# Attention followed by two feed-forward layers on one core: the outputs of the first four head pairs kept in PSUM until they are rounded, with other orders of all five queues

## Chip, core and metric

The kernel runs on one core of a Trainium2 chip. The metric is the device time of one execution in microseconds (us), from the median of several runs. The engines are called PE (TensorE), DVE (VectorE), ACT (ScalarE), POOL (GpSimd) and SP (SyncE, which here only issues DMAs). Each has a queue of its own, worked through in program order; semaphores tie the queues together.

## The reference, cut to what matters

Three stages in a row, all in float32: attention over q, k, v of shape (2, 8, 576, 64), an exact one over a band of 7 positions plus one over keys, queries and values averaged by fours; then a feed-forward layer with an ELU; then four gated experts.

```python
q_d, k_d, v_d = means over 4 neighbouring positions
out_up = repeat(softmax(q_d k_d^T / 8) v_d, 4)          # pooled part
out_local = softmax(where(|i - j| < 4, q k^T / 8, -1e9)) v
x = transpose_to_tokens(out_up + out_local)             # (1152, 512)
h = x @ w_in                                            # (1152, 2048)
g = where(h > 0, h, exp(min(h, 0)) - 1)
x = g @ w_out
for e in range(4):
    out += p[:, e] * (relu(x @ w1[e]) @ w2[e])
```

## The kernel before, in words

**Pairs.** The 16 heads of the two batches are taken as eight pairs u = 0..7 of two heads (one per half of the 128 partitions). For a pair, PE turns q and k (`turn_q`, `turn_k`, six transposes each), ACT and DVE copy them out of PSUM (`copy_qT`, `take_kT`), DVE forms the pooled sums (`take_qTs`, `take_kTs`), PE computes three sets of scores (`score(u, j)`: j = 0 pooled, 1 and 2 the two parts of the band), DVE takes row maxima, ACT exponentials (`exponentiate`), DVE reciprocals of the sums, POOL normalises, PE turns the attention (`turn_attn`), ACT and DVE copy it (`copy_attnT`, `copy_attnT_p`), and `mix(u)` (L585) multiplies it with the values on PE into two PSUM banks, the pair's output banks.

**From a pair's output to x.** `copy_pooled` (L1017, ACT) copies the pooled part to o_pooled. `add_outputs` (L1400, DVE) adds it to the local part, in two halves of 288 tokens, into x_sum, a tile in SBUF. Then x is split in two rounded parts: ACT copies it to x_hi (`split_x` L1024), and DVE subtracts x_hi from x_sum to make x_lo (`split_x` L1412, the instruction at L1415). For the last of the first four pairs both are done by halves (`split_last_x`, L1029 and L1418, the instructions at L1034 and L1423). There is one x_sum, so `add_outputs` of a pair waits for x_lo of the pair before (L1403).

**The feed-forward product.** Each product is three matmuls (hi x hi, hi x lo, lo x hi). The first layer goes block by block of 512 hidden columns: 8 groups "up" of 12 matmuls, each of 288 tokens, an ELU by ACT and DVE (`elu_parts`, `elu_max` L1430, `elu_hi` L1061, `elu_lo` L1436), then 8 groups "down". There are four banks for the groups (`MOE_BANKS`, 4 to 7), so group 4 waits until group 0 has been through the ELU (`bank_free1`, L619). The weights are split like x: ACT makes wa_hi and wb_hi (`first_wa`, `split_wb`), POOL wa_lo and wb_lo (`first_wa_lo` L1885, `split_w` L1806).

**Order of the work.** The first four pairs (batch 0) run alone, in an order written out by hand for each queue: SP from L420, PE from L879, ACT from L1222, DVE from L1655, POOL from L1890. The banks of each pair in this stretch stand in tables (L85 to L89). As soon as x of a pair is split, its k-slice (128 of the 512 input columns) is multiplied for the first four groups of block 0 (`open_groups`, L659; the matmuls L668 to L670). After the last slice `mixed_block1(0, 4)` follows (L674): the scores of pair 4 (`mixed_scores`), then group 4 and the rest of block 0 (`group1`, the matmuls of `product`, L614 to L616). From there on the four pairs of batch 1 go beside the blocks of the first layer, in loops; then come blocks by batch 1 and the experts, with seven products in place of eight.

At the end of the hand-written stretch ACT's queue reads `split_last_x(0)`, `split_last_x(1)`, `copy_qT(4)`, four `split_wb`, and only then the ELU of group 0; DVE's reads `add_outputs(3)`, `split_last_x(0)`, `take_kTs(4)`, `take_qTs(4)`, `split_last_x(1)`, and then the ELU of group 0; POOL's reads `sum_v(4)` and four `split_wb`.

## Time and profile before

| | us |
|---|---|
| runs shown | 642.1, 637.08, 637.45 (median 637.45) |
| the profiled execution, own time | 642.95 |
| its span, first to last instruction | 641.1 |
| busy in the span: PE, DVE, ACT, POOL | 629.3, 359.4, 285.1, 323.7 |
| mean granted clock of PE, as a share of full speed | 0.995 |

All times of rows are us from the start of the span. A row of a timeline gives the start, the time it took, the engine, the line of the kernel, the operation, output and inputs, and a count where several in a row are merged; in brackets the idle time before it and what ended it. A row of the chain of waits gives start, length and what the chain ran through. A row of the stages gives, after the stretch, its length, then for PE, PE's weight loads, DVE, ACT and POOL the busy time and number of instructions, then the granted clock of PE, the share of the DMA engines' time and GB/s. PE can show an instruction as busy while others overlap it, so what counts there is the distance between starts. The full clock is 2.4 GHz, 0.50 of it is 1.2 GHz.

### The profile page before, as it was taken

The page shows a single profiled execution, that of the slowest core. Times are in us where ns is not written, and L with a number is a line of the kernel's source. Part 1 is how long each engine was busy: PE and PEld are TensorE (multiplying, and loading weights), DVE is VectorE, ACT ScalarE, POOL GpSimd, SP SyncE. Part 2 cuts the span into 40 slices and gives each one's busy share as a digit, 9 for nine tenths or more (in the row PEclk, how much of TensorE's full clock was granted, in tenths as well). Part 3 has the DMA queues.
Part 4 walks back from the last instruction along what each step waited for, and adds up shares of the span by engine and source line. Part 5 has one row for each costly group of instructions (what it writes and reads, how often), then busy time and mean ns, then how long its engine had stood idle before and what let it go on. Part 6 is the DMA issues. An engine that isn't in the chain of part 4 may idle for free.

```text
span 641.1 us, 13098 instructions
## 1 busy us (share of the span) xinstructions
PE 629.3 (98%) x4748; PEld 584.2 (91%) x4748; DVE 359.4 (56%) x792; ACT 285.1 (44%) x793; POOL 323.7 (50%) x284
## 2 busy tenths in 40 slices
PE   8978999999999999999999999999999999999998
PEld 5868999999999999999899899899899899889987
DVE  5896565646567787763454364365265355355352
ACT  5967384847468677543152052152152152142120
POOL 4781536454496999998147056065064164160110
PEclk9997999999999999999999999999999999999999
DMA  9992344241132223112022012011012021010012
GB/s 186 200 232 67 92 118 131 77 105 65 66 113 85 67 72 124 66 37 97 0 66 67 1 65 65 0 65 65 0 65 65 0 65 65 1 67 1 0 50 98
DMA packets 51635, 46.10 MB, mean 72 GB/s; under 512 B 31632, under 2 KB 34192, under 8 KB 51600
## 3 DMA queue, kind: packets, MB, share of 16 engines
q1 hardware_dynamic: 50416, 45.34, 24.5%
q10 hardware_dynamic: 1184, 0.30, 0.2%
q8 instruction: 21, 0.34, 0.2%
q14 instruction: 14, 0.11, 0.1%
HBM read 43.27 MB, written 2.36 MB: 71 GB/s over the span
## 4 chain that ended last, share of the span: by engine, by line
PE 96%; DVE 2%; ACT 1%; issue 1%; DVEq 0%; ACTq 0%
PE psum L614 17%; PE psum L616 16%; PE psum L615 16%; PE psum L695 11%; PE psum L697 11%; PE psum L693 11%; PE psum L764 2%; PE psum L766 2%; PE psum L765 2%; PE psum L521 1%; DVE x_lo L1415 1%; PE psum L488 1%; PE psum L604 1%; PE psum L496 1%; PE psum L575 1%
## 5 line engine op out<-in xcount | busy, mean ns | idle before, releaser
L1808 POOL TENSOR_TENSOR wb_lo<-wb_raw,wb_hi 128x512 fp32r<-128x512 f32 x64 | 81.9, 1292 | 183.0 <-ACT wb_hi L1044 183.0
L1610 DVE SCALAR_TENSOR_TENSOR o_acc<-psum,gate_now,o_acc 128x512 f32<-128x512 f32 (+1 forms) x73 | 54.3, 743 | 125.7 <-PE psum L616 125.4
L616 PE MATMUL psum<-wb_hi,h_lo 128*128 128x512 f32 (+1 forms) x292 | 113.0, 387 | 0.0
L615 PE MATMUL psum<-wb_lo,h_hi 128*128 128x512 f32 (+1 forms) x292 | 113.0, 387 | 0.0
L614 PE MATMUL psum<-wb_hi,h_hi 128*128 128x512 f32 (+1 forms) x292 | 112.7, 386 | 0.0
L1154 ACT ACTIVATE h_hi<-psum 128x320 fp32r<-128x320 f32 (+1 forms) x128 | 52.5, 411 | 86.6 <-PE psum L697 51.8
L1808 POOL TENSOR_TENSOR wa_lo<-wa_raw,wa_hi 128x512 fp32r<-128x512 f32 x60 | 77.4, 1314 | 16.5 <-ACT wa_hi L1085 16.5
L1160 ACT COPY sums<-psum 128x256 f32<-128x256 f32 (+1 forms) x32 | 12.8, 400 | 153.7 <-PE psum L697 153.7
L697 PE MATMUL psum<-x_hi,wa_lo 128*128 128x256 f32 (+2 forms) x228 | 67.4, 296 | 0.0
L695 PE MATMUL psum<-x_lo,wa_hi 128*128 128x256 f32 (+2 forms) x228 | 67.3, 295 | 0.0
L693 PE MATMUL psum<-x_hi,wa_hi 128*128 128x256 f32 (+2 forms) x228 | 67.3, 295 | 0.0
L616 PEld LDWEIGHTS psum<-wb_hi,h_lo 128*128 128x128 f32 x292 | 54.8, 188 | 11.1
L615 PEld LDWEIGHTS psum<-wb_lo,h_hi 128*128 128x128 f32 x292 | 54.8, 188 | 10.8
L614 PEld LDWEIGHTS psum<-wb_hi,h_hi 128*128 128x128 f32 x292 | 54.8, 188 | 10.7
L1563 DVE SCALAR_TENSOR_TENSOR h_lo<-psum,h_hi 128x320 fp32r<-128x320 f32 (+1 forms) x128 | 54.8, 449 | 17.0 <-ACT h_hi L1154 17.0
L614 PE MATMUL psum<-h_hi,wb_hi 128*128 128x288 f32 x160 | 48.5, 303 | 0.0
L616 PE MATMUL psum<-h_hi,wb_lo 128*128 128x288 f32 x160 | 47.1, 295 | 0.0
L615 PE MATMUL psum<-h_lo,wb_hi 128*128 128x288 f32 x160 | 47.1, 294 | 0.0
L614 PE MATMUL psum<-x_hi,wa_hi 128*128 128x288 f32 x136 | 41.6, 306 | 5.0 <-DVE h_lo L1436 5.0
L695 PE MATMUL psum<-t_lo,s_hi 128*128 128x320 f32 (+2 forms) x152 | 44.9, 296 | 0.0
L697 PE MATMUL psum<-t_hi,s_lo 128*128 128x320 f32 (+2 forms) x152 | 44.9, 295 | 0.0
L693 PE MATMUL psum<-t_hi,s_hi 128*128 128x320 f32 (+2 forms) x152 | 44.9, 295 | 0.0
(202 smaller groups left out, 1678.3 us busy)
## 6 DMA issues: line engine op xcount, KB each, us to landing
wa_raw<-in_moe_w_in SPq DMA_DIRECT2D x8, 1024.0 KB, 5.3
wb_raw<-in_moe_w_out SPq DMA_DIRECT2D x8, 1024.0 KB, 5.0
wa_raw<-in_moe_w SPq DMA_DIRECT2D x8, 1024.0 KB, 4.9
wb_raw<-in_moe_w SPq DMA_DIRECT2D x8, 1024.0 KB, 5.0
out<-o_acc SPq DMA_DIRECT2D x8, 256.0 KB, 2.0
v_win<-in_v SPq DMA_DIRECT2D x20, 80.0 KB, 3.3
q_in<-in_q SPq DMA_DIRECT2D x10, 144.0 KB, 4.0
v_in<-in_v SPq DMA_DIRECT2D x5, 288.0 KB
```

The source lines that it names most:

```text
L614: nc.tensor.matmul(bank_cols, w_hi(n), x_hi_(n), start=(n == 0), stop=False)
L615: nc.tensor.matmul(bank_cols, w_hi(n), x_lo_(n), start=False, stop=False)
L616: last = nc.tensor.matmul(bank_cols, w_lo(n), x_hi_(n), start=False, stop=(n == chunks - 1))
L693: nc.tensor.matmul(bank, w_op[0][:, k, :], x_op[0][:, k, :], start=(start and k == 0), stop=False, skip_group_check=True)
L695: nc.tensor.matmul(bank, w_op[0][:, k, :], x_op[1][:, k, :], start=False, stop=False, skip_group_check=True)
L697: last = nc.tensor.matmul(bank, w_op[1][:, k, :], x_op[0][:, k, :], start=False, stop=(stop and k == 1), skip_group_check=True)
L764: nc.tensor.matmul(to, wb_hi[:, f, cols], h_hi[:, f, t], start=(f == 0), stop=False)
L765: nc.tensor.matmul(to, wb_hi[:, f, cols], h_lo[:, f, t], start=False, stop=False)
L1154: nc.scalar.activation(h_hi[:, 2 * fh + p, t0 + width * th:t0 + width * (th + 1)], psum[:, bank[p], 0:width], ACT.Relu).then_inc(h_hi_read ...
L1563: nc.vector.scalar_tensor_tensor(h_lo[at], bank(banks, p), 0.0, h_hi[at].bitcast(F32), ALU.max, ALU.subtract).then_inc(h_lo_ready, 1)
L1610: nc.vector.scalar_tensor_tensor(o_acc[:, m, cols], psum[:, DOWN2_BANKS[(MT * half + m + n) % 2], cols], gate_now[:, m:m + 1], o_acc[:, m, ...
L1808: nc.gpsimd.tensor_tensor(lo[:, c, :], raw[:, c, :], hi[:, c, :].bitcast(F32), ALU.subtract).then_inc(lo_ready, 1)
```

## The change

- `x_sum` goes away. `add_outputs` of the first four pairs writes the sum over the local part, in the pair's two output banks in PSUM; ACT rounds from there, and DVE subtracts with one operand in PSUM. `add_outputs` no longer waits for x_lo of the pair before. For the pairs of batch 1, whose sums lie in y_acc, nothing changes.
- A pair's two output banks are now taken until its x_lo is made. All bank tables of the stretch are new, and PE waits for x_lo before it writes in a bank held so; one such wait is new ahead of the scores of pair 4 (L679).
- The orders of the five queues in the stretch are new: the loads of q and k come first, then those of v; k of pair 4 is loaded ahead of the first weights; `turn_q` of pair 1 stands ahead of the first scores; the scores of pair 3 come before `mix(0)` and `mix(1)`; at the end of ACT's part `copy_qT(4)` stands between the two halves of `split_last_x`, and on DVE `take_kTs(4)` stands earlier.
- `local_scores` is new, and nothing calls it.

```diff
-Q_BANK, K_BANK = (4, 0, 3, 6), (1, 2, 0, 3)
-SCORE_BANKS = ((5, 6, 0, 6), (0, 0, 1, 5), (4, 5, 5, 1))
-TURN_P_BANK = (6, 2, 4, 2)
-TURN_BANKS = (None, (3, 6, 4, 4), (1, 7, 7, 2))
-OUT_BANK = (4, 2, 0, 2)
+Q_BANK, K_BANK = (5, 2, 3, 1), (0, 3, 5, 4)
+SCORE_BANKS = ((0, 3, 4, 6), (5, 0, 7, 5), (2, 7, 6, 7))
+TURN_P_BANK = (0, 2, 3, 3)
+TURN_BANKS = (None, (2, 6, 2, 2), (7, 7, 1, 3))
+OUT_BANK = (0, 5, 0, 2)
...
-        x_sum = sb1("x_sum", [128, SEQ])
...
+        def x_raw(u):
+
+            return psum[:, OUT_BANK[u]:OUT_BANK[u] + 2, 0:N1]
+
+        def in_halves(tokens):
+            return tokens.rearrange("p (a n) -> p a n", a=T1)
...
             load_q(0)
+            load_q(1)
             load_k(1)
-            load_q(1)
+            load_q(2)
             load_k(2)
+            load_q(3)
+            load_k(3)
             load_v_pooled(0)
-            load_q(2)
-            load_k(3)
+            load_v_rows(0)
             load_v_pooled(1)
-            load_q(3)
-            load_v_rows(0)
+            qk_used(0)
+            load_k(HALF_PAIRS)
             sp.dma_start(wa_raw[:], w_in_v[0]).then_inc(wa_loaded, 16)
             load_v_rows(1)
             load_v_pooled(2)
-            qk_used(0)
-            load_k(HALF_PAIRS)
             load_v_rows(2)
...
                         group1(i, 0, g, u if g == 3 else None)
                     elif g == 3:
+                        pe.wait_ge(x_lo_rest, 1)
                         scores_ready(u)
...
             turn_q(0)
             turn_k(0)
             fill(FILL_SUMS, FILL_BANK)
+            turn_q(1)
             pe.wait_ge(band_ready, 1)
             score(0, 1)
             score(0, 0)
+            pe.wait_ge(qT_copied, 2)
             turn_k(1)
             score(0, 2)
-            pe.wait_ge(exp_done[1], 1)
-            turn_q(1)
             score(1, 2)
+            pe.wait_ge(exp_done[0], 1)
+            score(1, 1)
+            turn_q(2)
             turn_k(2)
+            pe.wait_ge(exp_done[2], 1)
+            turn_attn(0, 1, ALONE)
+            pe.wait_ge(qT_copied, 3)
             score(1, 0)
-            pe.wait_ge(exp_done[2], 1)
-            turn_q(2)
-            pe.wait_ge(kT_copied, 3)
-            score(1, 1)
+            score(2, 2)
+            pe.wait_ge(exp_done[2], 2)
             turn_attn(0, 2, ALONE)
-            score(2, 2)
             turn_k(3)
-            pe.wait_ge(exp_done[0], 2)
-            turn_attn(0, 0, ALONE)
+            pe.wait_ge(attnT_copied[1], 1)
+            turn_q(3)
             pe.wait_ge(attnT_copied[2], 1)
             score(2, 1)
             pe.wait_ge(kT_copied, 4)
-            turn_attn(0, 1, ALONE)
-            pe.wait_ge(exp_done[1], 2)
             score(2, 0)
-            pe.wait_ge(attnT_p_copied, 2)
-            turn_q(3)
+            pe.wait_ge(qT_copied, 4)
+            turn_attn(0, 0, ALONE)
+            score(3, 1)
+            turn_attn(1, 0, ALONE)
+            pe.wait_ge(exp_done[2], 3)
+            score(3, 0)
             mix(0, ALONE)
-            turn_attn(1, 0, ALONE)
-            pe.wait_ge(qT_copied, 4)
+            pe.wait_ge(exp_done[1], 3)
             turn_attn(1, 2, ALONE)
-            pe.wait_ge(exp_done[1], 3)
+            pe.wait_ge(attnT_p_copied, 4)
+            turn_k(HALF_PAIRS)
+            pe.wait_ge(exp_done[0], 4)
+            turn_attn(1, 1, ALONE)
+            pe.wait_ge(attnT_copied[2], 2)
             score(3, 2)
-            turn_attn(1, 1, ALONE)
-            pe.wait_ge(out_free, OUT_CREDIT + 2)
+            pe.wait_ge(kT_copied, 5)
+            turn_attn(2, 0, ALONE)
+            pe.wait_ge(exp_done[1], 4)
+            mix(1, ALONE)
+            pe.wait_ge(attnT_p_copied, 6)
+            turn_attn(3, 0, ALONE)
             turn_attn(2, 1, ALONE)
-            score(3, 1)
-            pe.wait_ge(attnT_copied[1], 2)
-            score(3, 0)
-            mix(1, ALONE)
+            pe.wait_ge(x_lo_ready, 1)
             turn_attn(2, 2, ALONE)
+            pe.wait_ge(exp_done[2], 4)
+            open_groups(0, 0, 0, 3)
             pe.wait_ge(attnT_copied[1], 3)
-            turn_attn(2, 0, ALONE)
-            pe.wait_ge(out_free, OUT_CREDIT + 4)
-            turn_k(HALF_PAIRS)
-            pe.wait_ge(attnT_copied[2], 3)
-            open_groups(0, 0, 0, 3)
-            pe.wait_ge(attnT_p_copied, 6)
+            turn_attn(3, 1, ALONE)
+            pe.wait_ge(attnT_p_copied, 8)
+            open_groups(0, 0, 0, 0)
+            mix(2, ALONE)
+            turn_attn(3, 2, ALONE)
+            pe.wait_ge(x_lo_ready, 2)
+            open_groups(0, 0, 0, 2)
+            open_groups(0, 0, 1, 3)
             open_groups(0, 0, 0, 1)
-            turn_attn(3, 1, ALONE)
-            pe.wait_ge(exp_done[2], 4)
-            mix(2, ALONE)
-            pe.wait_ge(kT_copied, 5)
-            turn_attn(3, 2, ALONE)
-            pe.wait_ge(exp_done[0], 4)
-            open_groups(0, 0, 0, 2)
-            pe.wait_ge(attnT_copied[1], 4)
-            open_groups(0, 0, 0, 0)
-            pe.wait_ge(attnT_copied[2], 4)
-            turn_attn(3, 0, ALONE)
-            open_groups(0, 0, 1, 3, 1, 0)
+            open_groups(0, 0, 1, 0, 2, 1)
             mix(3, ALONE)
-            open_groups(0, 0, 1, 2)
-            open_groups(0, 0, 2, 2, 0)
+            pe.wait_ge(x_lo_ready, 3)
             turn_q(HALF_PAIRS)
-            open_groups(0, 0, 2, 1, 3)
+            open_groups(0, 0, 2, 0, 3, 1, 2)
             open_groups(0, 0, 3, 0, 1, 2, 3)
 
             mixed_block1(0, HALF_PAIRS)
...
             def split_x(u, b, i):
                 act.wait_ge(out_free, OUT_CREDIT + 2 * u + 2)
-                raw = y_acc[:, i, SEQ:2 * SEQ] if b else x_sum[:]
-                nc.scalar.copy(x_hi[:, i, b * SEQ:(b + 1) * SEQ], raw).then_inc(x_hi_ready, 1)
+                raw = y_acc[:, i, SEQ:2 * SEQ] if b else x_raw(u)
+                to = x_hi[:, i, b * SEQ:(b + 1) * SEQ]
+                nc.scalar.copy(to if b else in_halves(to), raw).then_inc(x_hi_ready, 1)
 
             def split_last_x(half):
 
                 u = HALF_PAIRS - 1
                 t = slice(N1 * half, N1 * (half + 1))
                 act.wait_ge(out_free, OUT_CREDIT + 2 * u + half + 1)
-                nc.scalar.copy(x_hi[:, u, t], x_sum[:, t]).then_inc(x_hi_rest if half else x_hi_ready, 1)
+                nc.scalar.copy(x_hi[:, u, t], psum[:, out_banks(u, ALONE)[half], 0:N1]).then_inc(x_hi_rest if half else x_hi_ready, 1)
...
             copy_qT(0, ALONE)
+            copy_qT(1, ALONE)
             exponentiate(0, 1, ALONE)
             exponentiate(0, 0, ALONE)
-            copy_qT(1, ALONE)
             exponentiate(0, 2, ALONE)
+            copy_qT(2, ALONE)
             exponentiate(1, 2, ALONE)
-            copy_qT(2, ALONE)
+            copy_attnT(0, 1, ALONE)
+            exponentiate(1, 1, ALONE)
+            copy_attnT(0, 2, ALONE)
             exponentiate(1, 0, ALONE)
-            copy_attnT(0, 2, ALONE)
-            exponentiate(1, 1, ALONE)
+            copy_qT(3, ALONE)
             exponentiate(2, 2, ALONE)
-            copy_attnT(0, 1, ALONE)
-            copy_qT(3, ALONE)
             exponentiate(2, 1, ALONE)
+            exponentiate(2, 0, ALONE)
+            exponentiate(3, 0, ALONE)
+            copy_attnT(1, 2, ALONE)
             copy_pooled(0, ALONE)
-            exponentiate(2, 0, ALONE)
+            copy_attnT(1, 1, ALONE)
             first_wa(0)
-            copy_attnT(1, 2, ALONE)
-            copy_attnT(1, 1, ALONE)
+            exponentiate(3, 1, ALONE)
             split_x(0, 0, 0)
+            exponentiate(3, 2, ALONE)
             first_wa(1)
-            exponentiate(3, 1, ALONE)
             copy_pooled(1, ALONE)
             copy_attnT(2, 1, ALONE)
             copy_attnT(2, 2, ALONE)
-            exponentiate(3, 2, ALONE)
-            exponentiate(3, 0, ALONE)
+            first_wa(2)
             split_x(1, 0, 1)
+            copy_pooled(2, ALONE)
             copy_attnT(3, 1, ALONE)
             copy_attnT(3, 2, ALONE)
-            copy_pooled(2, ALONE)
-            first_wa(2)
+            split_x(2, 0, 2)
             first_wa(3)
-            split_x(2, 0, 2)
             copy_pooled(3, ALONE)
             split_last_x(0)
+            copy_qT(HALF_PAIRS, MIXED)
             split_last_x(1)
-            copy_qT(HALF_PAIRS, MIXED)
             split_wb(0, 0)
...
             def add_outputs(u, mode, i=None):
 
-                if not isinstance(u, int) or u > 0:
+                if mode == MIXED:
                     dve.wait_ge(x_lo_ready, u)
                 dve.wait_ge(o_pooled_copied, u + 1)
-                raw = x_sum[:] if mode == ALONE else y_acc[:, i, SEQ:2 * SEQ]
                 for half, (t0, t1) in enumerate(((0, OUT_SPLIT), (OUT_SPLIT, SEQ))):
                     pooled = o_pooled[:, t0 // FACTOR:t1 // FACTOR].unsqueeze(2).to_broadcast([128, (t1 - t0) // FACTOR, FACTOR])
-                    nc.vector.tensor_tensor(raw[:, t0:t1].rearrange("p (j r) -> p j r", r=FACTOR),
-                                            psum[:, out_banks(u, mode)[half], 0:t1 - t0].rearrange("p (j r) -> p j r", r=FACTOR),
+                    local = psum[:, out_banks(u, mode)[half], 0:t1 - t0]
+                    total = local if mode == ALONE else y_acc[:, i, SEQ + t0:SEQ + t1]
+                    nc.vector.tensor_tensor(total.rearrange("p (j r) -> p j r", r=FACTOR),
+                                            local.rearrange("p (j r) -> p j r", r=FACTOR),
                                             pooled, ALU.add).then_inc(out_free, 1)
 
             def split_x(u, b, i):
                 dve.wait_ge(x_hi_ready, u + 1)
-                raw = y_acc[:, i, SEQ:2 * SEQ] if b else x_sum[:]
-                nc.vector.tensor_tensor(x_lo[:, i, b * SEQ:(b + 1) * SEQ], raw,
-                                        x_hi[:, i, b * SEQ:(b + 1) * SEQ].bitcast(F32), ALU.subtract).then_inc(x_lo_ready, 1)
+                raw = y_acc[:, i, SEQ:2 * SEQ] if b else x_raw(u)
+                lo, hi = x_lo[:, i, b * SEQ:(b + 1) * SEQ], x_hi[:, i, b * SEQ:(b + 1) * SEQ].bitcast(F32)
+                if not b:
+                    lo, hi = in_halves(lo), in_halves(hi)
+                nc.vector.tensor_tensor(lo, raw, hi, ALU.subtract).then_inc(x_lo_ready, 1)
 
             def split_last_x(half):
 
                 u = HALF_PAIRS - 1
                 t = slice(N1 * half, N1 * (half + 1))
                 dve.wait_ge(x_hi_rest if half else x_hi_ready, 1 if half else u + 1)
-                nc.vector.tensor_tensor(x_lo[:, u, t], x_sum[:, t], x_hi[:, u, t].bitcast(F32), ALU.subtract
+                nc.vector.tensor_tensor(x_lo[:, u, t], psum[:, out_banks(u, ALONE)[half], 0:N1], x_hi[:, u, t].bitcast(F32), ALU.subtract
                                         ).then_inc(x_lo_rest if half else x_lo_ready, 1)
...
             take_kT(1)
             row_max(0, 2, ALONE)
             reciprocals(0, 1)
+            take_kTs(1)
             reciprocals(0, 0)
-            take_kTs(1)
+            row_max(1, 2, ALONE)
             take_qTs(1)
-            row_max(1, 2, ALONE)
+            reciprocals(0, 2)
+            take_qTs(2)
             take_kT(2)
-            reciprocals(0, 2)
+            row_max(1, 1, ALONE)
             row_max(1, 0, ALONE)
+            reciprocals(1, 2)
+            take_kTs(2)
             scale_max(1)
-            take_kTs(2)
-            reciprocals(1, 2)
-            take_qTs(2)
-            row_max(1, 1, ALONE)
             row_max(2, 2, ALONE)
             take_kT(3)
+            reciprocals(1, 1)
             reciprocals(1, 0)
-            copy_attnT_p(0, ALONE)
+            take_kTs(3)
             row_max(2, 0, ALONE)
             row_max(2, 1, ALONE)
-            reciprocals(1, 1)
+            scale_max(2)
             take_qTs(3)
-            scale_max(2)
+            copy_attnT_p(0, ALONE)
             reciprocals(2, 2)
+            row_max(3, 0, ALONE)
+            copy_attnT_p(1, ALONE)
             reciprocals(2, 1)
-            take_kTs(3)
-            add_outputs(0, ALONE)
-            copy_attnT_p(1, ALONE)
-            row_max(3, 2, ALONE)
+            reciprocals(2, 0)
             row_max(3, 1, ALONE)
-            reciprocals(2, 0)
-            split_x(0, 0, 0)
-            reciprocals(3, 1)
-            row_max(3, 0, ALONE)
-            add_outputs(1, ALONE)
-            copy_attnT_p(2, ALONE)
-            reciprocals(3, 2)
             take_kT(HALF_PAIRS)
             reciprocals(3, 0)
+            add_outputs(0, ALONE)
+            row_max(3, 2, ALONE)
+            copy_attnT_p(2, ALONE)
+            reciprocals(3, 1)
+            split_x(0, 0, 0)
+            take_kTs(HALF_PAIRS)
+            reciprocals(3, 2)
+            copy_attnT_p(3, ALONE)
+            add_outputs(1, ALONE)
             split_x(1, 0, 1)
             add_outputs(2, ALONE)
-            copy_attnT_p(3, ALONE)
             split_x(2, 0, 2)
             add_outputs(3, ALONE)
             split_last_x(0)
-            take_kTs(HALF_PAIRS)
             take_qTs(HALF_PAIRS)
             split_last_x(1)
...
```

## Rows read from the trace of the kernel before

**Rows 1.** The page: PE's busy share and granted clock in 40 equal slices, in tenths
```profile
PE   8978999999999999999999999999999999999998
...
PEclk9997999999999999999999999999999999999999
```

**Rows 2.** Stages; columns as told in the section on the profile before
```profile
0.00:45.85 45.85, 41.66 (x648) 32.97 (x648) 35.09 (x81) 32.71 (x140) 30.68 (x50) 1.00 1.03 209
45.85:50.87 5.02, 0.00 (x1) 0.03 (x1) 4.77 (x4) 1.69 (x5) 3.26 (x3) 0.71 0.49 76
50.87:55.00 4.13, 4.13 (x18) 4.13 (x19) 2.22 (x6) 2.32 (x8) 0.00 (x0) 0.52 0.65 236
```

**Rows 3.** The chain of waits in order of time: start, length, engine and line
```profile
49.35 0.46 DVE psum L1430
49.83 0.41 ACT h_hi L1061
...
52.16 0.24 PE psum L615
...
55.00 0.14 PE psum L615
```

**Rows 4.** Timeline of PE
```profile
1.21 4.02 PE L481 MATMUL psum<-zeros 128*128 128x512 bf16 x9 [1.21 <-DVE zeros L1644]
...
40.73 0.37 PE L668 MATMUL psum<-x_hi,wa_hi 128*128 128x288 f32 x1 [1.13 <-DVE x_lo L1415]
...
50.87 0.58 PE L614 MATMUL psum<-x_hi,wa_hi 128*128 128x288 f32 x1 [5.05 <-DVE h_lo L1436]
```

**Rows 5.** Timeline of DVE
```profile
27.68 0.73 DVE L1415 TENSOR_TENSOR x_lo<-x_sum,x_hi 128x576 fp32r<-128x576 f32 x1
...
37.02 3.56 DVE L1415 TENSOR_TENSOR x_lo<-x_sum,x_hi 128x576 fp32r<-128x576 f32 x1
40.62 0.82 DVE L1408 TENSOR_TENSOR x_sum<-psum,o_pooled 128x288 f32<-128x288 f32 x2
41.57 0.46 DVE L1423 TENSOR_TENSOR x_lo<-x_sum,x_hi 128x288 fp32r<-128x288 f32 x1
...
43.64 5.78 DVE L1423 TENSOR_TENSOR x_lo<-x_sum,x_hi 128x288 fp32r<-128x288 f32 x1
...
83.48 0.45 DVE L1436 TENSOR_TENSOR h_lo<-psum,h_hi 128x288 fp32r<-128x288 f32 x1
```

**Rows 6.** Timeline of POOL
```profile
37.47 2.50 POOL L1887 TENSOR_TENSOR wa_lo<-wa_raw,wa_hi 128x512 fp32r<-128x512 f32 x2
...
43.47 0.73 POOL L1798 TENSOR_TENSOR v_sum<-v_sum,v_part 72x256 f32<-72x256 f32 x1
44.17 4.94 POOL L1808 TENSOR_TENSOR wb_lo<-wb_raw,wb_hi 128x512 fp32r<-128x512 f32 x4
...
82.37 1.28 POOL L1808 TENSOR_TENSOR wb_lo<-wb_raw,wb_hi 128x512 fp32r<-128x512 f32 x1 [0.29 <-ACT wb_hi L1044]
```

**Rows 7.** Timeline of ACT
```profile
39.07 0.29 ACT L1021 ACTIVATE o_pooled<-psum 128x144 f32<-128x144 f32 x1 [2.08 <-PE psum L604]
41.11 0.80 ACT L1034 CAST x_hi<-x_sum 128x288 fp32r<-128x288 f32 x2 [1.75 <-DVE x_sum L1408]
42.29 0.65 ACT L983 ACTIVATE qT<-psum 128x576 f32<-128x576 f32 x1 [0.39 <-PE psum L488]
42.84 2.17 ACT L1044 CAST wb_hi<-wb_raw 128x512 fp32r<-128x512 f32 x4
44.91 0.41 ACT L1052 ACTIVATE sums<-psum 128x288 f32<-128x288 f32 x1
...
46.12 0.44 ACT L1055 ACTIVATE sums<-sums 128x288 f32<-128x288 f32 x1
```

**Rows 8.** The load of wb at line L439: issue, and time to landing
```profile
L439 SPq DMA_DIRECT2D wb_raw<-in_moe_w_out x1: 509/509/509, 32.4 to 32.4; - x1
...
DMA to landing us min/median/max: 8.3/8.3/8.3
```

More of the change, by code:

```diff
@@ L504, in turn_in, with band_mask @@
                 turn_k(u)
+            def band_mask(j, bank, n, h):
+                c0, (e0, e1) = SPANS[j][0], BAND_RUNS[j][n]
+                rows = slice(HD * h, HD * (h + 1))
+                nc.tensor.matmul(psum[part_of(h, j), bank, WIN * (e0 - c0):WIN * (e1 - c0)],
+                                 ident2[rows, rows], band_of(h, e0, e1), start=(n == 0), stop=False,
+                                 skip_group_check=True)
             def band_masks(j, bank):
-                c0 = SPANS[j][0]
-                for n, (e0, e1) in enumerate(BAND_RUNS[j]):
+                for n in range(len(BAND_RUNS[j])):
                     for h in range(2):
-                        rows = slice(HD * h, HD * (h + 1))
-                        nc.tensor.matmul(psum[part_of(h, j), bank, WIN * (e0 - c0):WIN * (e1 - c0)],
-                                         ident2[rows, rows], band_of(h, e0, e1), start=(n == 0), stop=False,
-                                         skip_group_check=True)
+                        band_mask(j, bank, n, h)
             def local_score(u, j, s, bank, alone_in_cols=False):
@@ L545, in score, with local_scores @@
                         local_score(u, j, s, bank)
+            def local_scores(u):
+                pe.wait_ge(qT_copied, u + 1)
+                pe.wait_ge(kT_copied, u + 1)
+                banks = [None] + [score_bank(u, j, ALONE) for j in (1, 2)]
+                for n in range(2):
+                    for h in range(2):
+                        for j in (2, 1):
+                            band_mask(j, banks[j], n, h)
+                first, second = range(*SPANS[1]), range(*SPANS[2])
+                for n in range(len(second)):
+                    local_score(u, 2, second[n], banks[2])
+                    if n < len(first):
+                        local_score(u, 1, first[n], banks[1])
             def pooled_score(u, t):
```

16 lines of the change are left out of this document (8 added, 8 removed).

## The prediction

> **What bounds the kernel now.** I read the page's slices first, to find where TensorE (PE) is not full; then the stages, the chain of waits, and the timelines of the four engines around the one hole. What the reader is to see:
>
> The slices of PE show 9 from the fifth slice (64 us) to the last but one, and so do those of its granted clock; the fourth (48 to 64 us) has 8 and 7 [rows 1]. From there the kernel is a full PE stream that the change doesn't touch. All that can be won or lost lies in the first 55 us. There PE is busy 41.66 of the first 45.85 us, then does nothing for 5.02 us, then runs 4.13 us at a mean granted clock of 0.52 [rows 2]. In these 4.13 us a matmul step takes 0.24 us, against 0.14 right after [rows 3]. So the hole has two prices: 5.05 us of idleness before line L614 [rows 4] and 4.13 x (1 - 0.14/0.24) = 1.7 us of slow stepping.
>
> Why the hole is so long stands in the DVE rows. The subtraction that makes x_lo took 0.73 us for 576 columns at 27.68, 3.56 us for the same at 37.02, and for half the columns 0.46 us at 41.57 but 5.78 us at 43.64 [rows 5]. Beside the two long ones GpSimd (POOL) is at work without a break: wa_lo from 37.47 to 39.97, and a sum and four wb_lo from 43.47 to 49.11 [rows 6]. The subtractions end 0.6 and 0.3 us after POOL stops. Both operands of a long one lie in SBUF (x_sum, x_hi), as POOL's do. A DVE subtraction with one operand in PSUM, at 83.48, took 0.45 us [rows 5] wholly inside a wb_lo of POOL that kept its 1.28 us [rows 6]. So a DVE instruction with two SBUF operands is shut out while POOL works back to back, and one with a PSUM operand isn't. The last of these, 43.64 to 49.42, holds DVE while the exponentials that its next instruction (L1430, at 49.35 in the chain) wants have been ready since 46.56 [rows 7].
>
> **The change, part by part.**
>
> *x sums in PSUM.* add_outputs writes in place. In PSUM such a write took 0.46 us for 288 columns (L1430) [rows 3], and the pair of adds into SBUF 0.82 [rows 5]: no difference. The subtraction of 576 columns from two PSUM banks has no row; it lies between 0.73 (SBUF, undisturbed) and 2 x 0.45 (two halves from PSUM) [rows 5]; I take 0.75. ScalarE (ACT) reading 576 columns of two banks took 0.65 [rows 7]. What goes is the shut-out: 3.56 - 0.75 = 2.8 us of DVE time at pair 2, and 5.78 - 0.46 = 5.3 at pair 3.
>
> *What is late next: the chain behind the last mix.* Call M the end of mix(3) on PE. In the new order ACT and DVE do after it: pooled copy 0.29, first add 0.41, first rounding 0.40, qT copy 0.65, second rounding 0.40, four wb_hi 2.17, the relu and exponential of the first two groups 46.56 - 44.91 = 1.65 [rows 5, 7], rounding h_hi 0.41 [rows 3], subtraction h_lo 0.45 [rows 5]. With a few hundredths at each handover that is 7.05 us, and then group 4 (L614) can start, since it takes the bank of group 0. PE itself has, from M to its last score, the same 24 matmuls, turn_q and scores as between 40.73 [rows 4] and 45.85: 5.1 us. So a gap of about 1.95 us stays, whatever M is; ACT's queue, with the four wb_hi in front, sets it.
>
> *Where M comes.* Of the first 45.85 us PE was idle 45.85 - 41.66 = 4.19. Of that 1.21 is the start, which stays, and 1.13 is the wait for the blocked x_lo [rows 4], which goes; 1.85 are small waits. With w for the small waits of the new order, the last score ends at 45.85 - 1.13 - 1.85 + w = 42.87 + w, and M = 37.77 + w. w lies between 0 and 3.0. In the new order I still see PE wait for DVE's copy of the third pair's keys (it stands behind six other DVE instructions) and, ahead of mix(1), for ACT's last exponentials; I take w = 1.45, near the old 1.85. So M = 39.2, the scores end at 44.3, and group 4 starts at 39.2 + 7.05 = 46.25, not 50.87: 4.6 us earlier; between the ends of w, 6.0 to 3.1.
>
> *The clock.* In the hole the mean granted clock was 0.71 [rows 2]: 2.4 GHz for the first 42% and 1.2 after that, so it fell when PE had been idle for 2.1 us. In the idle stretch of 1.13 us before 40.73 it didn't fall (1.00 for the whole stage to 45.85) [rows 2, 4]. My gap of 1.95 lies between the two stretches; I take it as not falling, and the 1.7 us go.
>
> *The added wait.* PE now waits for the second half of x_lo before the scores of pair 4; behind it stand the scores and group 4. DVE has that half by about M + 3.1 (qT is there at M + 1.85, its pooled sums cost no more than a subtraction of that width, 0.75, then 0.46); PE comes to the scores at M + 3.8, and they could slip by the 1.95 us of the gap without moving group 4. Cost nothing; if the cover is gone, what exceeds 2.7 us.
>
> *Queues.* SP only reorders loads: the same bytes stand ahead of wb, whose load was issued at 32.4 and landed 8.3 us later, at 40.7 [rows 8]. ACT wants it at M + 2.25 = 41.45. Cost nothing; each us that it came later than 41.45 would be a us. POOL's order moves only v sums and normalisations of the pairs, and its wb_lo, done at 49.11 before [rows 6], are wanted by group 8, four groups of twelve steps of 0.14 us behind group 4, at 53. The held banks are paid in w.
>
> **Sum.** This execution took 642.95 us; 4.6 + 1.7 = 6.3 makes 636.65. But the three runs shown were 642.1, 637.08 and 637.45: one like this execution and two 5 us shorter. After the slices of [rows 1] there is no room for 5 us, only the hole has it: had the subtraction at 43.64 taken 0.46, h_hi would have followed the exponentials at 46.56, and group 4 would have started at 47.5, with a gap of 1.7: 3.35 + 1.7 = 5.05 us less, and 642.1 - 5.05 = 637.05. So I read the two short runs as those in which DVE came in ahead of POOL, and the median, 637.45, as free of the hole already. Against them the change is worth 47.5 - 46.25 = 1.25 us. From 637.27, their mean, that is 636.0; from 642.1 - 6.3, 635.8. I forecast **636.0**, against a median of 637.45. By the ends of w it would be 634.6 to 637.5.
>
> The Trainium skill (SBUF — State Buffer, section Who interferes with whom) says that whichever of the two starts first holds the shared ports for its whole instruction. By that alone DVE would have got in after the sum at 43.47, by 44.2, and this execution would have ended near 637.9; by the row it would not, since 5.78 us passed through a sum and four more instructions [rows 5, 6]. The trace disagrees with so short a hold, and how often the long one comes is what separates my forecast from the first rival.
>
> **Rivals.**
> 1. *The hole was in all the runs.* If the short runs were short for another reason (a profile may stretch an execution), each loses 6.3 us: 637.45 - 6.3 = 631.15. For it: the shut-out is in the code order, not in luck. Against: 5 us have no other place in the trace, and the sizes agree. 0.13.
> 2. *The clock falls in the gap: slower than before.* If the clock falls in the remaining gap as it did in the hole, group 4 and the next run at 1.2 GHz for 1.7 us more, where the short runs of before, by my reading, had a gap of 1.7 and no fall. With handovers 0.3 us longer the gap is longer than the 2.1 us in which the clock still held: 636.0 + 1.7 + 0.3 = 638.0, 0.55 above the median. For it: 1.95 is near 2.1. Against: 1.13 didn't do it. 0.13.
> 3. *A load is late.* k of pair 4 now stands ahead of the first wa, and the v loads come after all q and k. If a load of the pairs, or wb, comes 2 us after its turn, M or the wb_hi move by 2 and the gap lowers the clock too: 636.0 + 2 + 1.7 = 639.7. For it: SP issues without a pause. Against: none of PE's waits of before that I have quoted was for a load. 0.06.
>
> **How the numbers follow.** The forecast has 0.68. About 1% (6.4 us, from 631.1 to 643.8) is what a measurement of this kernel can tell from no change. Faster by more than that: half of rival 1, 0.07. Slower by more: 0.03, for a load or a wait that costs three times rival 3. Within 1%: 0.90. The range of 8 in 10 leaves out rival 1 and the end of rival 3: 632.8 to 639.3; the forecast's own is 634.6 to 637.5.
>
> **What would show it.** Right: all x_lo of the first pairs near 0.75 and 0.46 us beside a busy POOL; mix(3) ending at 39.2 within 1; group 4 starting near 46.3 after 1.5 to 2.1 us of idleness released by h_lo; full clock after it; the three runs within a us of each other. Wrong: an x_lo of several us with its operand in PSUM (then the reading of the operands falls); clock below 1.00 after 46 us (rival 2); a wait of PE or ACT released by a DMA (rival 3); runs near 631 (rival 1); or a PE timeline with more than 3 us of waits ahead of mix(3).

## The result, and the profile after

| | before | changed |
|---|---|---|
| median of 11 runs each, us | 639.29 (637.08 to 643.04) | 636.19 (634.98 to 638.27) |
| the profiled execution, own time and span | 642.95, 641.1 | 638.27, 636.2 |
| its mean granted clock | 0.995 | 0.997 |

The ratio is 0.9938 [0.9911, 0.9965]: the changed kernel is 0.6% faster, which lies within the 1% that I called no change. The forecast was 636.0, in a range of 632.8 to 639.3.

The medians hide that each kernel has runs of several kinds. Over all runs of this study, sorted by time and by the mean granted clock that stands with each (with 11 of those of before no clock stands; there the time alone decides):

| kind of run | before, 89 runs | changed, 23 runs |
|---|---|---|
| clock held (1.0) | 44 at 637.1 to 638.1, median 637.4 | 14 at 634.7 to 636.4, median 635.3 |
| clock fell (0.997), no long hole | 19 at 638.7 to 639.5, median 639.1 | 9 at 636.9 to 638.3, median 637.6 |
| long hole, clock fell (0.997, 0.995) | 26 at 641.5 to 643.6, median 642.7 | none |

Of the runs of before one was profiled, a long one. That the other 25 have its hole, and that those near 639 have none, is read from their times and clocks alone.

The profile of the changed kernel that answers to the slices and stages of before [rows 1, 2]. First the page's slices:

```profile
PE   8989999999999999999999999999999999999998
...
PEclk9999999999999999999999999999999999999999
```

The stages around the end of the hand-written stretch, with the columns of before (length; busy time of PE, weight loads, DVE, ACT, POOL; granted clock; DMA share; GB/s):

```profile
0.00:43.54 43.54, 40.29 (x648) 32.31 (x648) 29.20 (x81) 31.57 (x137) 26.35 (x46) 1.00 1.02 202
43.54:46.24 2.70, 0.00 (x1) 0.03 (x1) 1.29 (x3) 2.60 (x9) 2.62 (x4) 1.00 1.17 280
46.24:50.50 4.26, 4.26 (x21) 4.26 (x22) 2.98 (x9) 3.02 (x11) 4.01 (x4) 0.60 0.55 87
```

The same 648 matmuls end at 43.54, not at 45.85. The idle stretch is 2.70 us long, where it was 5.02. But the clock still fell: through the whole idle stretch it was 1.00, and the 4.26 us after it had 0.60. The engines' timelines, which answer to rows 4 to 7, say what filled the gap; PE first, then DVE, POOL and ACT:

```profile
28.81 0.71 PE L623 MATMUL psum<-y_acc,v_sum 72*64 72x144 f32 x8 [1.12 <-ACT attn L1033]
...
37.73 0.81 PE L630 MATMUL psum<-attnT,h_spare 64*64 64x61 f32 x40
...
46.24 0.37 PE L640 MATMUL psum<-x_hi,wa_hi 128*128 128x288 f32 x1 [2.70 <-DVE h_lo L1468]
```

```profile
33.64 0.76 DVE L1448 TENSOR_TENSOR x_lo<-psum,x_hi 128x576 fp32r<-128x576 f32 x1 [0.70 <-ACT x_hi L1056]
36.23 0.76 DVE L1448 TENSOR_TENSOR x_lo<-psum,x_hi 128x576 fp32r<-128x576 f32 x1 [0.71 <-ACT x_hi L1056]
...
39.86 0.46 DVE L1455 TENSOR_TENSOR x_lo<-psum,x_hi 128x288 fp32r<-128x288 f32 x1
...
41.08 0.45 DVE L1455 TENSOR_TENSOR x_lo<-psum,x_hi 128x288 fp32r<-128x288 f32 x1
```

```profile
33.27 1.26 POOL L1919 TENSOR_TENSOR wa_lo<-wa_raw,wa_hi 128x512 fp32r<-128x512 f32 x1
...
36.01 0.74 POOL L1830 TENSOR_TENSOR v_sum<-v_sum,v_part 72x256 f32<-72x256 f32 x1
36.71 2.50 POOL L1919 TENSOR_TENSOR wa_lo<-wa_raw,wa_hi 128x512 fp32r<-128x512 f32 x2
43.09 0.73 POOL L1826 TENSOR_TENSOR v_sum<-v_in 72x256 f32<-72x256 f32 x1 [3.89 <-DMA v_in<-in_v]
```

```profile
41.51 2.18 ACT L1073 CAST wb_hi<-wb_raw 128x512 fp32r<-128x512 f32 x4 [0.84 <-DMA wb_raw<-in_moe_w_out]
```

Both x_lo of 576 columns shown take 0.76 us with POOL at work beside them, where one took 3.56 before [rows 5]. The two halves, 0.46 and 0.45, prove nothing here: POOL was idle for 3.89 us, up to 43.09, waiting for a load of v. The last mix ends at 37.73 + 0.81 = 38.54. Then something new ends the chain: ACT stood idle for 0.84 us until the load of wb came. The chain of waits shows what group 4 (L640) hung on, and the matmul steps behind it:

```profile
32.91 8.58 DMA wb_raw<-in_moe_w_out
...
45.73 0.37 DVE h_lo L1468
...
46.75 0.13 PE psum L642
...
47.82 0.24 PE psum L642
...
51.06 0.14 PE psum L642
```

The steps have 0.13 us at 46.75, 0.24 at 47.82, and 0.14 again at 51.06: the clock fell when PE had already resumed, and was low for some 4.26 x (1 - 0.60)/0.5 = 3.4 us, which costs 3.4 x (1 - 0.135/0.24) = 1.5 us.

### The profile page after: what moved, and what is told of

It is laid out like the page before. It is cut to its first block, busy times and chain, and to the rows that moved or that the text cites. A ratio compares the mean times of both kernels' runs of the same rounds, so it can differ in the third digit from the quotient of the medians.

```text
span 636.2 us, 13096 instructions
## 1 busy us (share of the span) xinstructions
PE 627.6 (99%) x4748; PEld 583.3 (92%) x4748; DVE 349.5 (55%) x792; ACT 284.8 (45%) x793; POOL 323.2 (51%) x284
## 4 chain that ended last, share of the span: by engine, by line
PE 92%; SPq 5%; DMA 1%; ACT 1%; issue 0%; DVE 0%
PE psum L640 17%; PE psum L642 17%; PE psum L641 17%; PE psum L722 11%; PE psum L724 11%; PE psum L720 11%; SPq L401 2%; PE psum L791 2%; PE psum L793 2%; PE psum L792 2%; DMA wb_raw<-in_moe_w_out 1%; SPq L388 1%; SPq L384 1%; PE psum L630 0%; PE psum L601 0%; PE psum L623 0%
## 5 line engine op out<-in xcount | busy, mean ns | idle before, releaser
L640 PE MATMUL psum<-wb_hi,h_hi 128*128 128x512 f32 (+1 forms) x292 | 112.7, 386 | 0.0
L640 PEld LDWEIGHTS psum<-wb_hi,h_hi 128*128 128x128 f32 x292 | 54.9, 188 | 10.7
L640 PE MATMUL psum<-h_hi,wb_hi 128*128 128x288 f32 x160 | 48.5, 303 | 0.0
L640 PE MATMUL psum<-x_hi,wa_hi 128*128 128x288 f32 x136 | 41.4, 304 | 2.7 <-DVE h_lo L1468 2.7
```

The lines of the kernel that those rows point to most:

```text
L640: nc.tensor.matmul(bank_cols, w_hi(n), x_hi_(n), start=(n == 0), stop=False)
```

## Experiments

Theory A was the one of the prediction: the shut-out of DVE by POOL makes the long hole; sums in PSUM end it; a gap set by ACT's queue is left. Theory B was that the new orders do most of it. What was open after the result was the kind of run at 639, the clock, and the load of wb. "Held" below are the runs in which the clock held.

### Before, with only the last pair's sum kept in PSUM (e1_psum_last)

```diff
+                        pe.wait_ge(x_lo_rest, 1)          # ahead of the scores of pair 4
-                nc.scalar.copy(x_hi[:, u, t], x_sum[:, t])
+                nc.scalar.copy(x_hi[:, u, t], psum[:, out_banks(u, ALONE)[half], 0:N1])
...
-                nc.vector.tensor_tensor(x_lo[:, u, t], x_sum[:, t], x_hi[:, u, t].bitcast(F32), ALU.subtract
+                nc.vector.tensor_tensor(x_lo[:, u, t], psum[:, out_banks(u, ALONE)[half], 0:N1], x_hi[:, u, t].bitcast(F32), ALU.subtract
```

> The kernel before with one part of the change: only the fourth pair's sum stays in PSUM and is rounded from there (and PE waits for it before the scores of pair 4); orders and banks are as before. Shut-out theory: the last half of x_lo takes 0.46 us instead of up to 5.8, group 4 starts near 47.5 instead of 50.87, the clock falls late or not at all, and the long runs of before (642 to 643) are gone: all runs between 636.5 and 639. Rival (the gain comes from the new orders, the place of the sum doesn't matter): runs spread as before, 637 to 643, and the hole of 5 us is in the profile.

Measured: median of 12 runs 638.78 (637.18 to 639.42), 0.9991 [0.9968, 1.0014]; 5 runs held, median 637.4, and 7 fell, median 639.0. No run was long. Its rows of DVE, and one of POOL:

```profile
37.03 3.58 DVE L1418 TENSOR_TENSOR x_lo<-x_sum,x_hi 128x576 fp32r<-128x576 f32 x1
...
44.74 0.45 DVE L1426 TENSOR_TENSOR x_lo<-psum,x_hi 128x288 fp32r<-128x288 f32 x1
```

```profile
44.62 5.01 POOL L1811 TENSOR_TENSOR wb_lo<-wb_raw,wb_hi 128x512 fp32r<-128x512 f32 x4 [0.54 <-ACT wb_hi L1045]
```

The pair that was left in SBUF is still shut out for 3.58 us. The last half, now from PSUM, takes 0.45 wholly inside the four wb_lo, which run from 44.62 to 49.63 in this profile: the place where 5.78 us went before [rows 5]. PE and the stages of this profile show what I had not looked for:

```profile
40.76 0.44 PE L668 MATMUL psum<-x_hi,wa_hi 128*128 128x288 f32 x1 [1.14 <-DVE x_lo L1418]
...
48.66 0.37 PE L614 MATMUL psum<-x_hi,wa_hi 128*128 128x288 f32 x1 [1.25 <-DVE h_lo L1439]
```

```profile
40.00:42.00 2.00, 1.25 (x6) 1.28 (x7) 1.86 (x5) 0.77 (x2) 0.14 (x1) 0.73 0.59 81
42.00:43.00 1.00, 1.00 (x8) 0.99 (x8) 0.70 (x2) 0.00 (x0) 1.00 (x2) 0.50 0.85 286
```

After the idle 1.14 us the clock is at 0.50 in 42 to 43, while the gap of 1.25 at the end left it alone. So two things that I had expected did not come: group 4 started at 48.66 and not near 47.5, and the clock fell early, not late or never. In the profile of before, the same wait, 1.13 us at the same place, had left it at 1.00 [rows 2, 4]. This run is of the kind at 639: a fall of the clock without the long hole. Whether the clock of before falls at the same place in its runs of that kind is not shown, since none of them was profiled.

### Before, with POOL's wb_lo held back until x_lo is done (e2_pool_waits)

```diff
                 sum_v(u)
+                pool.wait_ge(x_lo_rest, 1)
                 split_wb(i)
```

> The kernel before with its sums in SBUF, and one added wait: POOL doesn't begin the four wb_lo of the first block before the last half of x_lo is made. Shut-out theory: what held DVE was POOL's unbroken work, so x_lo is let in after the v sum at the latest, within 1.5 us; group 4 starts at 47.5 to 48.5 and all runs lie between 637 and 640. Rival (DVE is held by something else than POOL, or the operand's place matters by itself): x_lo still takes several us, runs still reach 642. For both: wb_lo ends up to 1 us later, with no cost ahead of group 8.

Measured: median of 12 runs 637.61 (637.14 to 639.43), 0.9982 [0.9959, 1.0005]; 8 held, median 637.3; 4 fell, 639.1; none was long. Group 4, the stages around it, and one row each of ACT, DVE and POOL:

```profile
47.63 0.37 PE L614 MATMUL psum<-x_hi,wa_hi 128*128 128x288 f32 x1 [1.75 <-DVE h_lo L1436]
```

```profile
46.00:48.00 2.00, 0.37 (x3) 0.40 (x4) 1.52 (x4) 1.94 (x7) 2.00 (x3) 1.00 1.02 180
48.00:50.00 2.00, 2.00 (x18) 2.00 (x17) 1.74 (x6) 1.50 (x5) 2.00 (x2) 1.00 0.50 106
```

```profile
42.91 2.17 ACT L1044 CAST wb_hi<-wb_raw 128x512 fp32r<-128x512 f32 x4
```

```profile
43.71 0.45 DVE L1423 TENSOR_TENSOR x_lo<-x_sum,x_hi 128x288 fp32r<-128x288 f32 x1
```

```profile
44.50 0.72 POOL L1794 TENSOR_TENSOR v_sum<-v_in 72x256 f32<-72x256 f32 x1 [4.47 <-DMA v_in<-in_v]
```

The prediction had worked out 47.5 and a gap of 1.7 for a run of before without the shut-out: 47.63 and 1.75, at full clock. But this profile does not show the edit at work: a late load of v kept POOL idle until 44.50, so the last x_lo, at 43.71, met nobody. The evidence for the edit is its twelve runs. Two unlike edits that share this, that the last x_lo can't be shut out by wb_lo, had no long run in 24; the kernel before had 8 among the 35 runs beside them, and 26 in 89 in all. At 8 in 35, none in 24 would come by chance about once in 500. So the long hole is the shut-out. What makes a run of before long is not shown; the landing of that load may decide it, since in the long profile POOL got it by 41.96 and was in the last step of the v sum when the last x_lo came [rows 5, 6].

### The new orders with the sums in SBUF (e3_orders_sbuf)

```diff
+        x_sum = sb1("x_sum", [128, SEQ])
...
-                if mode == MIXED:
+                if mode == MIXED or u > 0:
...
-                    total = local if mode == ALONE else y_acc[:, i, SEQ + t0:SEQ + t1]
+                    total = x_sum[:, t0:t1] if mode == ALONE else y_acc[:, i, SEQ + t0:SEQ + t1]
```

and both roundings read x_sum.

> The changed kernel with its orders and banks, but the sums again in x_sum in SBUF (one buffer, so each add waits for x_lo of the pair before). Shut-out theory: POOL works almost without a break from 27.7 to 39.2 in the changed kernel, so x_lo of pairs 0 to 2 takes 1 to 4 us instead of 0.76, the end of mix(3) moves from 38.5 to between 40 and 44, and the time is 1.5 to 6 us above the changed kernel: 637.5 to 642. The last half comes at about 41 to 45, and is held too if POOL is at its sums or wb_lo then. Rival (the orders make the gain): within 0.5 us of the changed kernel, 635 to 637.

Measured: median 636.8 (636.47 to 638.76), 0.9975 [0.9953, 0.9996]; 11 runs held, median 636.75, one fell. Two of the x_lo were held, as expected. But mix(3), expected at 40 to 44, ended at 38.71, and the time came out in the range of the rival, 635 to 637. DVE, PE and POOL:

```profile
32.65 1.99 DVE L1449 TENSOR_TENSOR x_lo<-x_sum,x_hi 128x576 fp32r<-128x576 f32 x1 [0.74 <-ACT x_hi L1057]
...
36.24 3.58 DVE L1449 TENSOR_TENSOR x_lo<-x_sum,x_hi 128x576 fp32r<-128x576 f32 x1 [0.74 <-ACT x_hi L1057]
...
42.06 0.44 DVE L1456 TENSOR_TENSOR x_lo<-x_sum,x_hi 128x288 fp32r<-128x288 f32 x1
```

```profile
34.69 0.40 PE L695 MATMUL psum<-x_hi,wa_hi 128*128 128x288 f32 x1 [0.70 <-DVE x_lo L1449]
...
39.87 0.71 PE L496 MATMUL psum<-ident,q_in 96*128 96x96 f32 x6 [1.16 <-DVE x_lo L1449]
...
46.28 0.37 PE L641 MATMUL psum<-x_hi,wa_hi 128*128 128x288 f32 x1 [1.35 <-DVE h_lo L1469]
```

```profile
32.76 1.26 POOL L1920 TENSOR_TENSOR wa_lo<-wa_raw,wa_hi 128x512 fp32r<-128x512 f32 x1
33.98 1.24 POOL L1827 TENSOR_TENSOR v_sum<-h_spare 72x256 f32<-72x256 f32 x1
...
36.00 0.73 POOL L1831 TENSOR_TENSOR v_sum<-v_sum,v_part 72x256 f32<-72x256 f32 x1
36.70 2.50 POOL L1920 TENSOR_TENSOR wa_lo<-wa_raw,wa_hi 128x512 fp32r<-128x512 f32 x2
```

DVE loses 1.99 - 0.76 + 3.58 - 0.76 = 4.05 us, and PE 0.70 and 1.16 of them. The second of these only comes out of the gap that ACT leaves anyway, which is 1.35 now. And the last half, at 42.06, is not shut out: in this profile it lies among POOL's v sums, and wb_lo starts only at 43.08. So for held runs theory B has a share: the orders alone are worth 637.4 - 636.75 = 0.65 us; the sums in PSUM, with no wait for a single x_sum, add 636.75 - 635.3 = 1.45. None of the twelve runs was long, which at 8 in 35 chance would give about once in 20: that the orders end the long runs is likely, not shown.

### The changed kernel again (e7_changed_again)

No edit: a second profile.

> The changed kernel once more, beside the two others: 635 to 638.3 as before, above 637 where the clock falls (0.997), under 636.5 where it holds. If the load of wb sets where group 4 starts, this profile's group 4 starts 4.7 us after ACT's first wb_hi.

Measured: median of 12 runs 635.98 (634.66 to 638.17), 0.9954 [0.9927, 0.9981]; 7 held, 5 fell. This profile, 634.86, is one with the clock held. Timelines of ACT and of PE, then the stages:

```profile
39.56 2.20 ACT L1073 CAST wb_hi<-wb_raw 128x512 fp32r<-128x512 f32 x4
```

```profile
44.32 0.37 PE L640 MATMUL psum<-x_hi,wa_hi 128*128 128x288 f32 x1 [1.76 <-DVE h_lo L1468]
```

```profile
42.50:44.32 1.82, 0.06 (x2) 0.03 (x1) 1.28 (x3) 1.76 (x7) 1.82 (x2) 1.00 1.28 292
44.32:48.00 3.68, 3.68 (x27) 3.68 (x28) 3.10 (x9) 3.15 (x12) 3.00 (x3) 1.00 0.47 75
```

wb had come in time (issued at 30.78, it landed 6.3 us later, at 37.1), ACT started on it 1.95 us earlier, and group 4 started 46.24 - 44.32 = 1.92 us earlier; the clock did not fall. 1.92 and the 1.5 of the clock make up the 638.27 - 634.86 = 3.41 us between the two profiles. In both, group 4 follows the start of wb_hi by the same time (4.73 and 4.76), and so it does in the kernels before with their old order (e2: 47.63 - 42.91 = 4.72). ACT's queue, and the load of wb when it is late, set the gap.

### The changed kernel, with the gap filled (e4_fill_gap)

```diff
                         scores_ready(u)
+                        fill(10, 0)
```

Ten matmuls on zeros, into a bank that is free, ahead of the scores of pair 4.

> The changed kernel with ten matmuls on zeros (0.21 us each) in the bank of the pooled scores, right before the scores of pair 4: the same work, but PE is idle some 0.6 us instead of 2.7 ahead of group 4. Theory (the clock that falls after the gap costs 1.7 to 2 us in the executions that show 0.997): no fall, group 4 still starts near 46.3, profile near 636 and all runs between 634.5 and 636.5. Rival (the spread of 635 to 638 comes from when the loads land, the clock follows it): the spread stays, with clock 1.000 in all.

Measured: median of 12 runs 635.83 (635.47 to 637.1), 0.9956 [0.9935, 0.9978]; the clock held in all twelve. In its stages PE has no idle time left:

```profile
43.00:45.00 2.00, 2.00 (x57) 1.34 (x55) 1.42 (x4) 1.94 (x6) 2.00 (x2) 1.00 1.30 284
45.00:50.00 5.00, 5.00 (x47) 4.93 (x40) 4.01 (x12) 4.08 (x16) 2.88 (x4) 1.00 0.38 60
```

The changed kernel fell in 9 of 23 runs, this one in none of 12. At 9 in 23, none in 12 would come by chance about once in 400. So the gap is what lowers the clock, and the fall is a part of what parts the changed kernel's two kinds, 1.5 of the 637.6 - 635.3 = 2.3 us between them. The rest looks like a longer gap in the runs that fell, as in the first profile (2.70 against 1.76); whether a late wb also brings on the fall was not tested apart. The edit buys little: against held runs of the changed kernel it loses 635.83 - 635.3 = 0.5. The ten matmuls run past the moment at which group 4 could start: mix(3) ended at 37.99, 6.76 us later (the distance in e7) is 44.75, and group 4 started at 45.10.

### wb_hi later, on the changed kernel and on the kernel before (e5_wb_later, e6_before_wb_later)

The four wb_hi of block 0 go between the ELUs, as in the later blocks:

```diff
-            split_wb(0, 0)
-            split_wb(0, 1)
-            split_wb(0, 2)
-            split_wb(0, 3)
...
-                    group1(i, 0, g, between.get(g, ()), this_wb=not isinstance(i, int))
+                    group1(i, 0, g, between.get(g, ()))
```

> The changed kernel with one more edit: ACT makes the four wb_hi of the first block between the ELUs of groups 0 to 3, as it does in the later blocks, not all four ahead of the ELU of group 0. Theory (group 4 waits for ACT's queue, in which the wb_hi, and the load of wb, stand ahead of the first ELU; 4.7 us from the landing of wb to group 4): group 4 starts right behind the scores, at 43.5 to 44.3, PE is idle under 0.5 us there, the clock doesn't fall, and all runs lie between 632.5 and 634.5, some 2 to 4 us under the changed kernel. wb_lo may then be 0.5 us late for group 8. Rival (the bank of group 0, the ELU itself or DVE sets group 4): the gap stays above 1.5 us and the time within 0.5 us of the changed kernel.

> The kernel before with the same edit of ACT's order alone; its sums stay in SBUF. Shut-out theory: POOL's wb_lo now come after the last half of x_lo, because wb_hi does, so DVE is held by a v sum at most (under 1.5 us); group 4 starts at 46 to 46.7, right behind the scores; no runs at 642, none with a fallen clock, all between 635.3 and 637. Rival (the place of the sum in PSUM is needed to get rid of the long runs): runs at 642 stay.

Measured: on the changed kernel 635.09 (634.68 to 636.61), 0.9933 [0.9907, 0.996]; on the kernel before 637.51 (637.24 to 637.86), 0.9963 [0.9937, 0.9989]; twelve runs each, the clock held in all. Both were expected lower. PE, and the stage of block 0, of the first:

```profile
44.30 0.37 PE L640 MATMUL psum<-x_hi,wa_hi 128*128 128x288 f32 x1 [0.87 <-DVE h_lo L1464]
...
51.49 0.37 PE L640 MATMUL psum<-h_hi,wb_hi 128*128 128x288 f32 x1 [0.55 <-DVE h_lo L1464]
```

```profile
44.00:60.00 16.00, 15.15 (x114) 14.96 (x115) 11.11 (x36) 14.90 (x55) 9.20 (x10) 1.00 0.46 114
```

The gap shrinks to 0.87 us, but a wait of 0.55 comes up at group 8, and ACT (the fourth busy time) is at work for 14.90 of the 16 us. The kernel before has the same two waits, 0.87 and 0.55, with ACT busy for 15.60. In this stretch ACT is the bound, and work moved back within its queue comes back as a wait. What the edit does is to end the falls, and in the kernel before the long runs too, whose held runs stay where they were (637.5). PE of the kernel before with the edit shows one thing more:

```profile
40.61 0.38 PE L668 MATMUL psum<-x_hi,wa_hi 128*128 128x288 f32 x1 [1.12 <-DVE x_lo L1411]
```

The wait behind which the clock fell in e1 is still there, 1.12 us long, and the clock held in all twelve runs. What had become shorter is the last gap. At 19 falls in 63, none in 12 would come by chance about once in 75. That speaks for the last gap as the place of most falls in the runs of before near 639.

### The first wb_hi on DVE (e8_wb_on_dve)

On the kernel of e5, so that ACT has one wb_hi less:

```diff
-                if this_wb and g < FC:
+                if this_wb and g < FC and not (isinstance(w, int) and w == 0 and b == 0 and g == 0):
...
+            dve.wait_ge(wb_loaded, 16)
+            nc.vector.tensor_copy(wb_hi[:, 0, :], wb_raw[:, 0, :]).then_inc(wb_hi_ready, 1)
```

> The kernel of e5 with the first of the four wb_hi made by DVE, which is idle there from its last x_lo to the first ELU maximum, and POOL with it. Theory (in block 0 ACT's queue is the bound: the wb_hi moved back in e5 come back as 0.87 us ahead of group 4 and 0.55 us ahead of group 8): with 0.52 us less on ACT both waits shrink by about 0.5, group 4 starts near 43.8, group 8 waits 0.1 or nothing, no clock falls, median 633.9 to 634.7, 0.4 to 1.0 under e5's 635.09. Rival (the ELU chain itself, PE's bank or DVE is the bound): within 0.3 us of e5.

Measured: median of 9 runs 634.51 (634.19 to 636.4), 0.9927 [0.9898, 0.9957], the clock held in all: the fastest version here, 0.6 us under e5 (the held runs of before beside each, 637.42 and 637.55, differ by 0.1) and 1.7 under the median of the changed kernel. DVE made the copy in 0.42 us at 40.41, where ACT takes 0.62 for one:

```profile
42.86 0.37 PE L640 MATMUL psum<-x_hi,wa_hi 128*128 128x288 f32 x1 [0.35 <-DVE h_lo L1464]
...
50.05 0.37 PE L640 MATMUL psum<-h_hi,wb_hi 128*128 128x288 f32 x1 [0.55 <-DVE h_lo L1464]
```

The gap ahead of group 4 falls to 0.35 us. The wait at group 8, expected at 0.1 or nothing, stays at 0.55: from group 4 to group 8 ACT has the same work as in e5, and both profiles have 7.19 us between the two.

## Why the prediction was right, and where its steps failed

**The shut-out: right in its effect, wrong in its condition.** x_lo with an operand in PSUM took 0.76 us beside a busy POOL (0.75 forecast), and in e1 0.45 inside the wb_lo (0.46 forecast); put back into SBUF two of them took 1.99 and 3.58 (e3). The row on which I had rested the second half was misread: the subtraction at 83.48 ends at 83.93, and the wb_lo of POOL at 83.65 [rows 5, 6], so only 0.17 us of it lay inside; e1 is the proof. That the hold can go on from one POOL instruction to the next is seen again: the x_lo of 36.24 in e3 began inside a v sum that ended at 36.73, and ended only at 39.82, after two wa_lo, which end at 39.20. By the rule of the Trainium skill (SBUF — State Buffer, section Who interferes with whom), by which the one that started first holds the ports for one instruction, it would have got in at 36.73. The trace doesn't agree.

But POOL "back to back" is not the condition. In e3 the x_lo of 32.65 got in when the wa_lo ended at 34.02, though POOL went on without a break: the v sum behind it took 1.24 us, where others take 0.73, and x_lo ended at 34.64. The kernel before has the same at pair 1, in rows of DVE and of POOL:

```profile
33.82 1.60 DVE L1415 TENSOR_TENSOR x_lo<-x_sum,x_hi 128x576 fp32r<-128x576 f32 x1 [0.19 <-ACT x_hi L1027]
```

```profile
34.76 1.24 POOL L1794 TENSOR_TENSOR v_sum<-h_spare 72x256 f32<-72x256 f32 x1
```

In all five profiles with x_sum in SBUF throughout or in part (before, e1, e2, e3, e6) a held x_lo got in where POOL's next instruction was a v sum or a normalisation, and was held on where it was a wa_lo or wb_lo. Why is open.

**The base: half right.** That the long runs of before have the hole and those at 637 don't follows from e1 and e2, and 637.27, my mean of two such runs, measured 637.4 over 44. Missed was the kind between them. I had taken "no fall in 1.13 us" from one execution; in 19 of the 63 runs without the long hole the clock fell. In e1 it is seen to follow that very wait; e6 keeps the wait and never fell, so in most of the runs of before it may be the last gap, of 1.7 us, which the forecast had taken as harmless in them.

**M and the scores: the right size, a bit better.** mix(3) ended at 38.54 (forecast 39.2), the scores at 43.54 (44.3). The wait ahead of mix(1) that I foresaw is there, 1.12 us at 28.81, and 0.38 in e7; w itself can't be read off, since the busy time of PE up to the scores also changed, from 41.66 to 40.29 us.

**Group 4: the right number by a wrong route.** It started at 46.24, and the forecast was 46.25. But the step "M + 7.05" measured 44.32 - 37.56 = 6.76 in e7, where nothing came late, and the profiled execution lost the difference and the earlier M to the load of wb: 38.54 + 6.76 + 0.84 = 46.14. The step that failed is "wb lands at 40.7, cost nothing". The load was issued at 32.91, not 32.4, took 8.58 us, not 8.3, and ACT wanted it 0.8 us before the 41.45 of the forecast: it waited 0.84. This is the third rival's mechanism, at less than half its size. The new order is not needed for it: the landing moves from run to run, from 37.1 in e7 to 42.5 in e2, which has the old order (issued at 33.13, 9.4 us). Whether an earlier issue of this load would end the wait was not tried.

**The clock: the step that failed.** "I take it as not falling" is right in 14 of 23 runs and wrong in 9, the profiled one among them: the second rival's mechanism, to which I gave 0.13, and whose 638.0 is the 637.6 that these runs have as their median. It failed because I took the clock to depend on the gap's length alone, between the 1.13 and 2.1 us of one execution, and because in the profiled run the late load made the gap 2.70, not 1.95. The length alone does not decide: it fell behind 1.14 us (e1) and not behind 1.76 (e7) or 1.75 (e2), and in the changed kernel's profile it fell after PE had resumed.

**The time.** Held runs against held runs the change is worth 637.4 - 635.3 = 2.1 us, where I had 1.25: M came earlier than thought, and where wb is in time group 4 gains 47.63 - 44.32 = 3.3 us on e2's profile. With 9 runs in 23 that give 2.3 back, the median falls at 636.2. That this is near 636.0 is luck: too small a gain for held runs was made up by falls that I had not counted, and few runs lie there. The first rival (a hole in all runs, 631) is out.

So, against a hole of 5 us in the profile of before, the change was worth 639.29 - 636.19 = 3.1 us in the median and 2.1 between held runs: seven in ten of the runs of before had no such hole, and there ACT's queue (four wb_hi in 2.17 us and the first ELUs) left a gap that no faster x_lo closes.

## What to carry to other kernels

Where DVE and POOL work side by side and one DVE operand can stay in PSUM, try leaving it there: here it was no faster alone, but it was not shut out, and the runs lost their longest kind. The edits that left the last x_lo in SBUF, but kept it from meeting wb_lo by an added wait or another order (e2, e3, e6), had no long run in 36 either. A hole in one profile is worth what the median run loses by it; look at the spread of the runs before pricing it. And when a wait goes, add up the queue of the engine that releases the next one: here ACT, and between held runs one copy given to DVE (e8, 0.6 us) did more than moving four within ACT's queue (e5, 0.2 us).
